# Linear attention and two feed-forward layers: chunks of a unit on four quarters of the array, outputs in two banks, updates a unit ahead

**Trace summary.** The page is one execution under the profiler, slowest core; times in us unless marked ns, Lnnn a source line. Parts: engine busy times, 40 slices in busy tenths (PEclk is TensorE's granted clock), DMA queues, the critical chain, the costliest instruction groups (busy, mean ns, idle before and its releaser), DMA issues.

```text
span 707.8 us, 14591 instructions
## 1 busy us (share of the span) xinstructions
PE 695.5 (98%) x5755; PEld 595.0 (84%) x5755; DVE 337.2 (48%) x795; ACT 173.2 (24%) x304; POOL 198.6 (28%) x250
## 2 busy tenths in 40 slices
PE   8799999999999999999999999999999999999998
PEld 5699999999998888888888888888788888788886
DVE  7876776767421323141313152332565455645454
ACT  1231111111142111331111321213342324422232
POOL 8878555555353000350001520003500004400000
PEclk9999999999999999999999999999999999999999
DMA  8956554444253000130000320001400002001011
GB/s 231 254 158 183 154 139 117 114 111 117 68 177 103 1 0 0 59 119 0 0 0 0 96 82 0 0 0 44 133 1 0 0 0 67 22 1 44 4 40 44
DMA packets 26398, 47.53 MB, mean 67 GB/s; under 512 B 4160, under 2 KB 15728, under 8 KB 26224
## 3 DMA queue, kind: packets, MB, share of 16 engines
q1 hardware_dynamic: 26064, 46.70, 22.2%
q10 hardware_dynamic: 288, 0.20, 0.1%
HBM read 43.31 MB, written 2.38 MB: 65 GB/s over the span
## 4 chain that ended last, share of the span: by engine, by line
PE 88%; DVE 5%; DMA 2%; SPq 2%; POOL 1%; issue 1%; ACT 1%; ACTq 0%; POOLq 0%; DVEq 0%
PE psW L823 10%; PE psW L824 9%; PE psW L825 9%; PE psH L823 8%; PE psH L824 8%; PE psH L825 8%; PE psA L824 6%; PE psA L825 6%; PE psA L823 6%; PE psY L824 4%; PE psY L825 4%; PE psY L823 4%; PE psA L853 3%; PE psY L886 2%; PE psY L903 1%; DMA arena<-in_r_t 1%
## 5 line engine op out<-in xcount | busy, mean ns | idle before, releaser
L410 POOL TENSOR_TENSOR w_lo<-raw,w_hi 128x768 fp32r<-128x768 f32 x48 | 90.5, 1896 | 349.5 <-ACT w_hi L712 349.1
L823 PE MATMUL psW<-h_hi,w_hi 128*128 128x512 f32 (+1 forms) x384 | 136.7, 356 | 2.0 <-DVE h_lo L681 1.9
L825 PE MATMUL psW<-h_hi,w_lo 128*128 128x512 f32 (+1 forms) x384 | 134.0, 349 | 0.0
L824 PE MATMUL psW<-h_lo,w_hi 128*128 128x512 f32 (+1 forms) x384 | 134.0, 349 | 0.0
L823 PE MATMUL psH<-x,w_hi 128*128 (+1 forms) x324 | 111.0, 343 | 2.2 <-DMA x<-x 2.1
L825 PE MATMUL psH<-x,w_lo 128*128 (+1 forms) x324 | 110.8, 342 | 0.0
L824 PE MATMUL psH<-x,w_hi 128*128 (+1 forms) x324 | 110.8, 342 | 0.0
L823 PEld LDWEIGHTS psW<-h_hi,w_hi 128*128 128x128 f32 x384 | 72.4, 189 | 14.4 <-issue 2.9
L825 PEld LDWEIGHTS psW<-h_hi,w_lo 128*128 128x128 f32 x384 | 72.5, 189 | 9.4
L824 PEld LDWEIGHTS psW<-h_lo,w_hi 128*128 128x128 f32 x384 | 72.5, 189 | 9.2
L641 DVE SCALAR_TENSOR_TENSOR h_lo<-psA,h_hi 128x512 fp32r<-128x512 f32 x36 | 24.9, 691 | 102.1 <-ACT h_hi L734 102.1
(11 more groups left out here) (110 smaller groups left out, 992.3 us busy)
## 6 DMA issues: line engine op xcount, KB each, us to landing
raw<-in_w_units SPq DMA_DIRECT2D x48, 384.0 KB, 3.0
arena<-in_rows SPq DMA_DIRECT2D x20, 288.0 KB, 2.8
arena<-in_v_l SPq DMA_DIRECT2D x20, 240.0 KB, 3.7
arena<-p_scratch SPq DMA_DIRECT2D x1, 2304.0 KB, 10.3
out<-acc SPq DMA_DIRECT2D x9, 256.0 KB, 2.1
arena<-in_k_t SPq DMA_DIRECT2D x20, 112.0 KB, 2.5
arena<-in_r_t SPq DMA_DIRECT2D x20, 112.0 KB, 3.5
arena<-in_rows SPq DMA_DIRECT2D x40, 48.0 KB, 2.7
```

The source lines that it names most:

```text
L410: nc.gpsimd.tensor_tensor(w_lo[:, f, :], raw[:, f % RAW, :], w_hi[:, f, :].bitcast(F32), ALU.subtract).then_inc(w_done, 1)
L823: pe.matmul(o, a_hi, b_hi, start=start, stop=False, skip_group_check=True)
L824: pe.matmul(o, a_hi, b_lo, start=False, stop=False, skip_group_check=True)
L825: return pe.matmul(o, a_lo, b_hi, start=False, stop=stop, skip_group_check=True)
```

**Timings so far.**

| what | value |
|---|---|
| median of 3 runs | 708.22 us (708.19 to 712.35) |
| profiled execution | 709.6 us, span 707.8 us |
| TensorE busy | 695.5 us (98%) |
| VectorE busy | 337.2 us (48%) |
| ScalarE, GpSimd busy | 173.2 us, 198.6 us |
| granted TensorE clock | 1.0 in all stretches |
| TensorE's share of the chain that ended last | 88% |

**Task.**

```python
# B, H, S, D = 2, 8, 768, 48
for t in range(S):                      # attention with a decaying state
    cur = einsum('bhd,bhe->bhde', u * kt, vt)
    y[:, :, t] = einsum('bhd,bhde->bhe', rt, state + cur)
    state = w * state + einsum('bhd,bhe->bhde', kt, vt)
x = y as (1536 tokens, 384)
p = domain_probs / domain_probs.sum(-1)         # E = 4 experts, F = 1024
for e in range(4): out += p[:, e] * (relu(x @ w1[e]) @ w2[e])
h = out @ w_in                                  # F = 2048
return elu(h) @ w_out
```

**Modification.** The second chunk of a unit writes its scores with the two heads exchanged, so the four products of a level use the four quarters of the array, each chunk with a bank of its own; `output` reads them in the same way, and the host exchanges the heads of the second chunk's values. The unit's output lies in two banks, one of which it shares with one bank of the first layer, so the first layer waits until the unit before has been evacuated. `update` runs a unit ahead of its use. VectorE's order in a unit changes. The row u is loaded once and spread over the partitions by a matmul with ones. The first tile's tail moves are issued by SyncE, in two halves. The last expert tile's gating goes to separate buffers, and two of its sums are added in the next tile.

```diff
-        psH2 = [ps(f"psH{i}") for i in range(2)]
+        psYH = ctx.enter_context(nc.psum_tensor("psYH", [P, 2, 512], F32))
+        psH2 = [psYH[:, 1, :], ps("psH1")]
-        psY = ps("psY")
+        psY = psYH[:, 0, :]
...
+        def y_chunk(c):
+            return psYH[:, c, TW:TW + CH]
...  # SyncE
-            sp.dma_start(un[:, :, :].rearrange("p i d -> p (i d)"), u_row.broadcast_to([P, GP * D2])).then_inc(
-                un_in, 16)
+            sp.dma_start(un_row, u_row).then_inc(un_in, 16)
...
+            sp.wait_ge(xlo_done, 1)
+            for to, rows in tails(0, (1,)):
+                sp.dma_start(to, rows).then_inc(moved, 16)
             load_weights(2)
+            load_rk(5)
+            sp.wait_ge(xlo_done, GP - 1)
+            for to, rows in tails(0, (0,)):
+                sp.dma_start(to, rows).then_inc(moved, 16)
...  # VectorE, a unit
                 if u < NU:
                     mask(2 * u)
                     mask(2 * u + 1)
+                    states(u)
...
+                if j < JS:
+                    low_step(j)
+                if u + 1 < NU:
+                    dots(u + 1)
                 if u + 2 < NU:
                     keys(u + 2)
                     queries(u + 2)
                 if j < JS:
-                    low_step(j)
-                if u < NU:
-                    states(u)
-                if j < JS:
                     low_step(j + 1)
-                if u + 1 < NU:
-                    dots(u + 1)
...  # VectorE, the last expert tile
-            def elu_tile(G, t, after=None):
+            last = [gated[:, 0, :], gated[:, 1, :], neg[:, 1, :]]
+            for o in range(KT):
+                gate_out(E - 1, NT - 1, o, last[o])
+            add_out(E - 1, NT - 1, 2, last[2])
+
+            def elu_tile(G, t, after=None, rest=None):
...  # TensorE
             def update(u):
 
                 pe.wait_ge(ks_done, u + 1)
+                if u:
+                    pe.wait_ge(st_done, states_to(u - 1))
                 if u > LAG:
-                    pe.wait_ge(am_done, 2 * u + 2)
+                    pe.wait_ge(am_done, 2 * u)
...
-            def scores(a):
+            def scores(u):
...
                 for l in range(NL):
-                    for hd in range(2):
-                        rows = slice(HP * hd, HP * hd + D)
-                        mm = pe.matmul(psA[a % 2][HB * hd:HB * (hd + 1), l * HB:(l + 1) * HB],
-                                       kc[rows, u % 2, l, cols], rs[rows, u % 2, l, cols], start=True, stop=True,
-                                       skip_group_check=True)
-                mm.then_inc(a_mm, 1)
+                    for c in range(2):
+                        cols = slice(c * HB, (c + 1) * HB)
+                        for hd in range(2):
+                            rows, to = slice(HP * hd, HP * hd + D), hd ^ c
+                            mm = pe.matmul(psA[c][HB * to:HB * (to + 1), l * HB:(l + 1) * HB],
+                                           kc[rows, u % 2, l, cols], rs[rows, u % 2, l, cols], start=True, stop=True,
+                                           skip_group_check=True)
+                        if l == NL - 1:
+                            mm.then_inc(a_mm, 1)
...  # local(a)
                     if u:
                         pe.wait_ge(xlo_done, u)
+                    if u >= LAG:
+                        pe.wait_ge(hlo_done, 2 * (u - LAG) + 1)
...
-            def output(a):
+            def output(u):
...
                 for l in reversed(range(NL)):
-                    b = LV[l]
-                    for hd in range(2):
-                        rows = slice(HB * hd, HB * (hd + 1))
-                        pe.matmul(second(y[HP * hd:HP * hd + D, :], b),
-                                  vl[home(u)][rows, (l * 2 + c) * D:(l * 2 + c + 1) * D],
-                                  am[rows, a % 2, l * HB:(l + 1) * HB],
-                                  start=False, stop=False, skip_group_check=True)
+                    for c in range(2):
+                        for hd in range(2):
+                            at = hd ^ c
+                            rows = slice(HB * at, HB * (at + 1))
+                            mm = pe.matmul(second(y_chunk(c)[HP * hd:HP * hd + D, :], LV[l]),
+                                           vl[home(u)][rows, (l * 2 + c) * D:(l * 2 + c + 1) * D],
+                                           am[rows, c, l * HB:(l + 1) * HB],
+                                           start=False, stop=False, skip_group_check=True)
+                mm.then_inc(b_mm, 1)
...  # first_step(j)
+                if j % 2 == 0 and LAG + j // 2 <= NU:
+                    pe.wait_ge(xlo_done, LAG + j // 2)
...  # TensorE, a unit
-                    if u < LAG:
-                        update(u)
                     local(2 * u)
                     local(2 * u + 1)
-                    if u >= LAG:
-                        update(u)
+                    if LAG <= u < NU - 1:
+                        update(u + 1)
...
-                    output(2 * u)
-                    output(2 * u + 1)
+                    output(u)
                     carried(u)
                     if u + 1 < NU:
-                        pe.wait_ge(st_done, states_to(u))
-                        scores(2 * u + 2)
-                        scores(2 * u + 3)
+                        scores(u + 1)
+                        if u < LAG:
+                            update(u + 1)
```

More of the change, by code:

```diff
@@ L170, in build @@
         gateT = acc[0:E * (TOK // P), free + GP * CH:free + GP * CH + P]
-        psH2 = [ps(f"psH{i}") for i in range(2)]
+        un_row = pb0[0:1, 2 * VL:2 * VL + GP * D2]
+        ones = pb0[0:1, 2 * VL + GP * D2:2 * VL + GP * D2 + P]
+        psYH = ctx.enter_context(nc.psum_tensor("psYH", [P, 2, 512], F32))
+        psH2 = [psYH[:, 1, :], ps("psH1")]
         psA = [ps(f"psA{i}") for i in range(2)]
         psW2 = [ps(f"psW{i}") for i in range(2)]
-        psY = ps("psY")
+        psY = psYH[:, 0, :]
         psP = ps("psP")
@@ L181, in build @@
         un_in = sem("un_in")
+        ones_done = sem("ones_done")
+        un_mm = sem("un_mm")
+        un_done = sem("un_done")
         ident_got = sem("ident_got")
@@ L213, in build @@
         am_done = sem("am_done")
+        b_mm = sem("b_mm")
         o_mm = sem("o_mm")
@@ L259, in heads_of, with copied @@
             return [slice(0, D), slice(HP, DP)] if split else [slice(0, DP)]
+        def copied(u, i):
+            return u + u // GP + i + 1
         def x_unit(k, u, rows):
@@ L264, in x_unit, with tails @@
             return x3[rows, k, :] if qq == 0 else x[rows, k, qq - 1, t * TW:(t + 1) * TW]
-        def tails(t):
+        def tails(t, heads=(0, 1)):
             part = HP - D
@@ L270, in tails, with by_chunk @@
                      x3[HP * hd + part * g:HP * hd + part * (g + 1), :, :].bitcast(F32))
-                    for hd in range(2) for g in range(KT)]
+                    for hd in heads for g in range(KT)]
         def y_unit(rows):
-            return psY[rows, 0:TW]
+            return psYH[rows, :, TW:TW + CH]
+        def y_chunk(c):
+            return psYH[:, c, TW:TW + CH]
+        def by_chunk(ap):
+            return ap.rearrange("p (c t) -> p c t", c=2)
         def added(u, i):
@@ L358, in _ @@
             load_vl(3)
+            sp.wait_ge(xlo_done, 1)
+            for to, rows in tails(0, (1,)):
+                sp.dma_start(to, rows).then_inc(moved, 16)
             load_weights(2)
+            load_rk(5)
+            sp.wait_ge(xlo_done, GP - 1)
+            for to, rows in tails(0, (0,)):
+                sp.dma_start(to, rows).then_inc(moved, 16)
+            load_nat(5)
             load_weights(3)
-            load_rk(5)
-            load_nat(5)
             load_vl(4)
@@ L463, in _ @@
             wait(pool, padded, 2 * EARLY + 1)
-            wait(pool, un_in, 16)
+            wait(pool, un_done, 1)
             products(0)
@@ L547, in evacuate @@
             def evacuate(u):
[L548 to L551, removed]
+                for i, rows in enumerate(heads_of(u)):
+                    dve.wait_ge(xhi_done, copied(u, i))
+                    ins = nc.vector.tensor_tensor(by_chunk(x_unit(1, u, rows)), y_unit(rows),
+                                                  by_chunk(x_unit(0, u, rows).bitcast(F32)), ALU.subtract)
                 ins.then_inc(xlo_done, 1)
@@ L584, in _ @@
             nc.vector.memset(am[:, :, :], 0.0).then_inc(warm, 1)
+            nc.vector.memset(ones, 1.0).then_inc(ones_done, 1)
             nc.vector.memset(vv[:, :, :, :, :, D:HP].rearrange("p b a c h d -> p (b a c h) d"), 0.0).then_inc(padded, 1)
@@ L597, in _ @@
             queries(0)
+            keys(1)
             dots(0)
-            keys(1)
             queries(1)
@@ L625, in _, with gate_out, add_out @@
                 if j < JS:
-                    low_step(j)
-                if u < NU:
-                    states(u)
```

(113 more changed lines are left out.)

**Predicted.** TensorE was taken to bound the kernel from about 35 to 180 us. Quarters 22 us, update 3, most of 2.1 for tail moves and about 1 for the last tile make 28, less 3: 708 - 25 = 683 us, range 675 to 693.

**Outcome.** The edit saved 2.7% of the run time.

The changed kernel takes 689.67 us (median of 6 runs, 687.02 to 691.65) against 708.23 us; the ratio is 0.9729, with a 95% interval of 0.9696 to 0.9763. The profiled execution took 690.99 us, with a span of 689.2 us (before 707.8).

A forecast was written before the change was run, and what follows sets the result against it.

The forecast's parts named there:

- The estimate of 13 to 17 ns a record on four quarters: Scores and values on four quarters: 13 to 17 ns a record, so each takes 0.53 to 0.68 us, taken as 0.58.
- the pair: Scores and values together, moved from two quarters of the array to four: saves about 1.1 us a unit.
- The first four units: No gain from quarters there, since VectorE paces them, with 16.3 of 20 us busy.
- the quarters' saving in twenty units: The fifth to the last unit, taken as bound by TensorE: about 1.1 us a unit, 22 us in all.
- The update a unit ahead: Takes away the carried product's wait for states; not every unit has it: 3 us.
- The earlier tail moves: Tail moves issued earlier can take away most of the 2.1 us in which the first layer waited for x.
- The last expert tile: The reordered last expert tile may give about 1 us.
- The 3 us set aside for VectorE and the shared bank: Taken off the 28 us: VectorE's load must fit its unit, and the first layer waits for the previous unit's evacuation.
- The load of 5.3 us for VectorE: VectorE's load of about 5.3 us a unit has to fit into some 6.4 us.
- The forecast's way to a slower kernel: Quarters sharing output partitions not together; bank waits 0.5 us in each of 20 units: 718 us; slower by over 1%: 0.03.

**Why the prediction came out as it did.**

**The main cause.** Of the 18.6 us that the span lost, 16.7 us come from sixteen units, the ninth to the last, which went from 128.0 to 111.3 us; the work behind the units gives 2.4 us, and the first eight units cost 0.5 us. The 16.7 us take two parts of the change together: scores and values on four quarters of the array at once, and the state's update, with VectorE's making of the states, a unit ahead. With the two chunks' scores and values issued one after the other again, the kernel took 699.6 us and these units 121.4 us; with the update and the states put back into their own unit and the quarters left at work, it took 700.7 us and they took 122.4 us. So, with the rest of the change, either part alone gives 6.6 or 5.6 us there, and both give 16.7 us.

**What was right.** TensorE bounds these units, so its own work counts in full. The estimate of 13 to 17 ns a record on four quarters, taken from the update that used four already, held: 40 records of the values take 0.57 us, 14 ns each, where two quarters took 1.12 us. Scores went from 1.27 to 0.73 us, above the 0.53 to 0.68 us of the forecast, which left the ramp out; but the pair saved 1.09 us, where 1.1 was forecast. The first four units gained nothing, as forecast: in them TensorE waited 3.6 us, in three waits, for VectorE's evacuation. The Trainium skill, "TensorEngine Tiling (Array Packing)", section "Tiling Modes", says that in 64x64 tiling four tiles load weights and multiply independently; these records agree.

**What was mis-sized: the number of units.** The sum of 708 - 25 = 683 us counted the quarters' saving in twenty units, from the fifth on; measured is a saving of 18.6 us. Up to the ninth unit's scores, which began at 64.85 us before and at 65.12 us after, nothing was gained; the fifteen units behind gained 1.09 us each. What took the saving back in the units before stands in the trace of the changed kernel: the granted clock was 0.50 from 35 to 38 us and from 59 to 62 us, TensorE waited 0.97 us for GpSimd's `ks` (operands of the update), and it stood still for 1.69 us within one unit's scores, near 55.4 us. The wait for `ks`:

```profile
53.03 0.60 POOL L455 TENSOR_TENSOR ks<-arena,pn 128x192 f32<-128x192 f32 x1
...
53.68 0.40 PE L875 MATMUL psA<-arena,ks 64*48 64x48 f32 x16 [0.97 <-POOL ks L455]
```

A full clock alone would not have given it all back, since GpSimd was close behind: its `ks` was ready only 0.3 to 0.4 us ahead of its use at 38.47 and 45.89 us and came late at 53.68 us. GpSimd makes seven of the eight low parts of the first expert's weights between 30 and 60 us, at 1.8 us each, beside the products of each unit, and is busy 29.5 of the 30 us. The forecast took its rows from 80 to 100 and from 120 to 140 us, where GpSimd was busy 11.2 and 10.6 of 20 us in the kernel before; from 40 to 60 us it was busy 18.10 us, the fifth busy time of this line (PE, PEld, DVE, ACT, POOL, granted clock, DMA share, GB/s):

```profile
40.00:60.00 20.00, 20.00 (x367) 19.51 (x362) 12.57 (x44) 5.12 (x11) 18.10 (x23) 1.00 0.47 147
```

Two runs bear on this. Filler that kept TensorE's clock at 1.00 through this stretch left the time at 689.9 us, with the waits for `ks` grown from 1.0 to 4.3 us; some of these followed waits of GpSimd for a DMA. With three of the eight low parts moved to VectorE, the wait for `ks` was gone there and the ninth unit's scores began 3.5 us earlier in the trace, in part because the clock did not fall a second time; in the measured time (688.3 us) the gain is too small to stand out. So GpSimd's queue as the next limit of these units is what the traces show; how much of the missing saving is its own, the clock's and the standstill's was not told apart.

**A price that was left out: the wait between values and carried product.** The second chunk's values reach an output bank from the other quarter than the carried product does, so the carried product's second half waits until the values are finished. In the four of the sixteen units whose carried product has 12 records it takes 0.51 to 0.52 us, where 0.34 us was the length with no wait before; in the twelve with 16 records it takes 0.51 to 0.61 us, where 0.45 us was about the shortest before. That is 0.17 us or about 0.1 us a unit, an estimate of 2 us in all. The difference of lengths is measured; that it is all due to this wait was not tested by itself. The Trainium skill, "TensorEngine Tiling (Array Packing)", section "Restrictions and Gotchas", says that different row tiles cannot use one PSUM bank at the same time. The wait keeps to this for products that go to the same partitions of a bank; no run here shows what would happen without it. Both kernels do let the two heads' values go from two row tiles into one bank with no wait between them, at different partitions, so the rule as the page puts it is wider than what they keep to.

**The update a unit ahead was worth more than its waits.** The forecast gave it 3 us, by the waits visible before. Putting it back, and VectorE's states with it, costs the changed kernel 11 us: once the values take 0.57 us instead of 1.12, they no longer cover VectorE's making of the states, and the carried product takes 0.91 us instead of 0.51, with an idle of 0.84 us for the states ahead of it in one unit. A wait that is hidden before a change can be bare after it.

**Smaller terms.** The earlier tail moves were to save most of the 2.1 us that the first layer waited; it then waited 2.0 us for VectorE's evacuation at the same place and started 1.0 us earlier. The last expert tile gave 1.5 us of shorter waits for `h_lo`, where 1 us was forecast. The 3 us set aside for VectorE and the shared bank were not lost where they were expected: from 62 us to the last unit the trace shows no wait of TensorE for either. The load of 5.3 us for VectorE in units of 6.4 us, of which the rows cited show neither number, came out at some 5.5 us (16.2 of 20 us) in units of about 6.8 us.

**Where it could have ended on the other side.** The forecast's way to a slower kernel was quarters that do not run together and waits at the shared bank. The nearest to the first is the run with the chunks one after the other: at 699.6 us it is still 9 us faster than before, which the rest of the change keeps. Waits at the shared bank do not show behind 62 us.

**What stays open.** Inside one unit's scores TensorE stood still for 1.69 us near 55.4 us with nothing that the profile shows as awaited, and the clock fell after it. It was not tried what held it. The two parts' 4.5 us that neither gives alone fit the states' wait, which the trace of the update put back shows; they were not split further. The times of single stretches come from one profile of each kernel; the whole times, of several runs each, agree with them (10 and 11 us lost with either part taken out).

**What to carry to other kernels.**

When small products already run in pairs, look in the same trace for a group that runs on four quarters: its spacing, here 13 ns, was close to the price that the others then had (14 ns). Before multiplying a saving by the number of units, read every engine's busy time in each stretch, the ones off the path too; a stretch in which another engine is busy 18 of 20 us may give little back, as here. And what a shortened step used to hide, here the making of the states, has to be moved ahead in the same change.

**What the runs showed of the hardware.**

TensorE's clock fell to half, the lower of its two levels (1.2 GHz), while work was running: the granted clock was 0.50 from 35 to 38 us, and matmuls of 256 columns that followed each other by 0.12 us came 0.21 us apart. The fall came a microsecond after a gap of 2.04 us, with TensorE busy 9.4 of the 13.7 us from 20 to 33.7 us. It fell once more, to 0.50 from 59 to 62 us, a microsecond and a half after the standstill of 1.69 us. With nearly the same gap, 2.1 us, and 11.1 of 14.7 us busy ahead of its end, the kernel before kept 1.00 here, and with the gaps filled the changed kernel kept it too. The same lines of the changed kernel, ahead of the fall and behind it:

```profile
34.50 0.28 PE L859 MATMUL psYH<-x,w_hi 128*128 128x256 f32 x1
34.62 0.33 PE L860 MATMUL psYH<-x,w_hi 128*128 128x256 f32 x1
34.75 0.42 PE L861 MATMUL psYH<-x,w_lo 128*128 128x256 f32 x1
34.96 0.42 PE L859 MATMUL psH<-x,w_hi 128*128 128x256 f32 x1
```

The start of a run also varies: the first scores began at 9.0 us with the chunks one after the other and at 11.1 us in the changed kernel, with the same work ahead of them. Comparing stretches between two profiles is safer than comparing times from the start.
